# Gate logits as four column-group products gathered by a 0/1 matrix, in a fused attention and two-MoE kernel

**Trace summary.** The page is one execution under the profiler, slowest core; times in us unless marked ns, Lnnn a source line. Parts: engine busy times, 40 slices in busy tenths (PEclk is TensorE's granted clock), DMA queues, the critical chain, the costliest instruction groups (busy, mean ns, idle before and its releaser), DMA issues.

```text
span 821.3 us, 13529 instructions
## 1 busy us (share of the span) xinstructions
PE 773.3 (94%) x4661; PEld 672.1 (82%) x4661; DVE 382.9 (47%) x787; ACT 307.6 (37%) x706; POOL 165.8 (20%) x196
## 2 busy tenths in 40 slices
PE   4888899999999999999999999999999399999999
PEld 3656688888888888999988888888888399888897
DVE  4757655543333465013354546465541422444454
ACT  3655666543443455234431222222220211333343
POOL 5333756421221232100010000000000232121221
PEclk9989999999999999999999999999999699999999
DMA  6645676754445352275665654645640157567730
GB/s 145 175 118 155 182 202 198 209 143 124 131 123 159 102 154 72 82 202 167 187 194 156 185 169 141 199 140 173 189 133 27 39 175 234 193 216 234 227 119 4
DMA packets 101542, 126.78 MB, mean 154 GB/s; under 512 B 15986, under 2 KB 62210, under 8 KB 101480
## 3 DMA queue, kind: packets, MB, share of 16 engines
q1 hardware_dynamic: 98392, 121.33, 50.3%
q0 software_dynamic: 2000, 3.77, 1.4%
q10 hardware_dynamic: 1088, 0.89, 0.5%
HBM read 92.58 MB, written 31.57 MB: 151 GB/s over the span
## 4 chain that ended last, share of the span: by engine, by line
PE 87%; DMA 4%; SPq 4%; issue 2%; DVE 2%; ACT 1%; POOL 0%; POOLq 0%; DVEq 0%; ACTq 0%
PE ps_hid L1439 11%; PE ps_h L1303 9%; PE ps_x L1353 8%; PE ps_x L1355 8%; PE ps_x L1354 8%; PE ps_h L1305 8%; PE ps_h L1304 8%; PE ps_o L1287 6%; PE ps_t L1261 3%; PE ps_y L1450 3%; PE ps_y L1451 3%; PE ps_y L1452 3%; PE ps_s L1246 2%; DMA k<-k_st 2%; PE ps_s L1247 2%
## 5 line engine op out<-in xcount | busy, mean ns | idle before, releaser
L1303 PE MATMUL ps_h<-xh,win_h 128*128 128x384 f32 x384 | 136.5, 355 | 3.4 <-ACT act L838 2.8
L1304 PE MATMUL ps_h<-xl,win_h 128*128 128x384 f32 x384 | 129.0, 336 | 0.0
L1305 PE MATMUL ps_h<-xh,win_l 128*128 128x384 f32 x384 | 129.0, 336 | 0.0
L1353 PE MATMUL ps_x<-wout_h,g_hi 128*128 128x512 f32 x288 | 116.3, 404 | 0.0
L1355 PE MATMUL ps_x<-wout_h,g_lo 128*128 128x512 f32 x288 | 113.0, 392 | 0.0
L1354 PE MATMUL ps_x<-wout_l,g_hi 128*128 128x512 f32 x288 | 112.2, 390 | 0.0
L838 ACT ACTIVATE act<-ps_h 128x384 f32<-128x384 f32 x96 | 47.1, 490 | 150.7 <-PE ps_h L1305 150.7
L968 DVE COPY pt<-ps_t 128x256 f32<-128x256 f32 (+4 forms) x113 | 49.3, 444 | 107.5 <-PE ps_t L1261 107.5
L1439 PEld LDWEIGHTS ps_hid<-rows_t,w_sb 128*128 128x128 f32 x768 | 89.0, 196 | 8.7 <-issue 8.3
L1439 PE MATMUL ps_hid<-rows_t,w_sb 128*128 128x128 f32 x768 | 90.5, 280 | 4.9 <-PE ps_y L1452 4.1
L826 ACT ACTIVATE prob<-ps_s,neg_max 128x128 f32<-128x128 f32 (+2 forms) x144 | 78.3, 546 | 10.4 <-DVE neg_max L962 10.2
(11 more groups left out here) (154 smaller groups left out, 1148.2 us busy)
## 6 DMA issues: line engine op xcount, KB each, us to landing
w_sb<-in_w SPq DMA_DIRECT2D x64, 512.0 KB, 5.3
hidden<-act SPq DMA_DIRECT2D x96, 192.0 KB, 2.4
g_raw<-hidden SPq DMA_DIRECT2D x72, 256.0 KB, 4.3
k_raw<-in_k_t SPq DMA_DIRECT2D x62, 144.0 KB, 3.0
q_raw<-in_q_t SPq DMA_DIRECT2D x32, 144.0 KB, 3.2
x2rows<-x SPq DMA_DIRECT2D x18, 256.0 KB, 2.3
out<-x SPq DMA_DIRECT2D x18, 256.0 KB, 2.6
k<-k_st SPq DMA_DIRECT2D x31, 144.0 KB, 3.0
```

Source lines behind the costliest of these rows:

```text
L1303: e.matmul(dst, win_h[:, f, kc, :], xh[slot][:, kc, :], start=kc == 0, stop=False)
L1304: e.matmul(dst, win_h[:, f, kc, :], xl[slot][:, kc, :], start=False, stop=False)
L1305: last = e.matmul(dst, win_l[:, f, kc, :], xh[slot][:, kc, :], start=False, stop=kc == KC - 1)
L1353: e.matmul(dst, hi, wout_h[:, f, :], start=f == 0, stop=False)
```

**Timings so far.**

| | us |
|---|---|
| median of 3 runs | 817.54 |
| lowest, highest | 816.6, 822.63 |
| the profiled execution's own time | 823.04 |
| its span in the trace | 821.3 |
| TensorE matmul busy | 773.3 (94%) |
| TensorE weight loads busy | 672.1 (82%) |
| VectorE busy | 382.9 (47%) |
| ScalarE busy | 307.6 (37%) |
| GpSimd busy | 165.8 (20%) |

**Reference program.**

```python
attn = softmax(block_causal(q @ k.T / sqrt(64))) @ v          # (4, 8, 576, 64)
x = attn.transpose(0, 2, 1, 3).reshape(2304, 512)
h = x @ w_in                                                  # (2304, 2048)
x2 = maximum(0.01 * h, h) @ w_out                             # (2304, 512)
do = x2 @ w_skip > 0
logits = x2[do] @ w_gate                                      # 8 experts
e = argmax(logits);  gate = softmax(logits)[e]
y[e] = gate * (maximum(x2[do] @ w1[e], 0) @ w2[e])            # F = 1024
out = x2;  out[do] = x2[do] + y
```

**Modification.** The gate weights are padded from 9 to 32 columns and become the stationary operand. Each of the four quarters of x2 (128 features) is multiplied into its own 32 columns of the array, and so its own 32 PSUM partitions, with 128 tokens moving. ScalarE copies the 128 x 128 result to SBUF (`copy_parts`). One piece later a product with a 0/1 matrix, `gather_parts`, turns it back to tokens by partition and sums the four quarters. The logits of a tile are then made after the fourth piece instead of the third. The 0/1 matrix is built on GpSimd with four more `affine_select`. The fill of the tile count is 128 for all experts, where it was 127 for all but the first, so that each expert has at least one tile.

```diff
+GCOL = P // KC
-MAX_TILES = NT + E - 1
+MAX_TILES = NT + E
-        wg = sb("wg", [P, KC, E + 1])
+        wg = sb("wg", [P, KC, GCOL])
+        parts = [sb(f"parts{i}", [P, P]) for i in range(2)]
+        gather_parts = sb("gather_parts", [P, E + 1])
-        N_TABLES = 16
+        N_TABLES = 20
@@ GpSimd
-            e.memset(fill[:, :], float(P - 1)).then_inc(s_tables, 1)
-            e.wait_ge(s_tables, 10)
+            e.memset(fill[:, :], float(P)).then_inc(s_tables, 1)
+            e.memset(gather_parts[:, :], 0.0).then_inc(s_tables, 1)
+            for c in range(KC):
+                e.wait_ge(s_tables, 11 + c)
+                e.affine_select(out=gather_parts[:, :], in_=gather_parts[:, :], compare_op=ALU.not_equal, fill=1.0,
+                                base=-GCOL * c, pattern=[[-1, E + 1]], channel_multiplier=1).then_inc(s_tables, 1)
-            e.memset(fill[:, 0:1], float(P)).then_inc(s_tables, 1)
@@ ScalarE
             def copy_x2t(t):
                 e.wait_ge(s_x2tp, t + 1)
                 if t >= 2:
+                    e.wait_ge(s_part, t - 1)
+                e.activation(x2t[t % 2][:, :, :].rearrange("p k c -> p (k c)"), ps_tr[:, :], ACT.Copy).then_inc(s_x2t, 1)
+
+            def copy_parts(t):
+                e.wait_ge(s_part, t + 1)
+                if t >= 2:
                     e.wait_ge(s_lg, t - 1)
-                e.activation(x2t[t % 2][:, :, :].rearrange("p k c -> p (k c)"), ps_tr[:, :], ACT.Copy).then_inc(s_x2t, 1)
+                e.activation(parts[t % 2][:, :], ps_cnt[:, 0:P], ACT.Copy).then_inc(s_parted, 1)
+                if qd == 2 and t >= 1:
+                    copy_parts(t - 1)
@@ TensorE
-            def logits(t):
-                m, j = divmod(t, TPB)
+            def logit_parts(t):
+
                 e.wait_ge(s_x2t, t + 1)
                 if t == 0:
                     e.wait_ge(s_wg, 16)
+                else:
+                    e.wait_ge(s_parted, t)
+                for c in range(KC):
+                    last = e.matmul(ps_cnt[GCOL * c:GCOL * (c + 1), 0:P], wg[:, c, :], x2t[t % 2][:, c, :],
+                                    start=True, stop=True)
+                last.then_inc(s_part, 1)
+
+            def logits(t):
+                m, j = divmod(t, TPB)
+                e.wait_ge(s_parted, t + 1)
+                if t == 0:
                     e.wait_ge(s_act, N_HID)
+                    e.wait_ge(s_tables, N_TABLES)
                 if m >= 2 and j == 0:
                     e.wait_ge(s_r, ROUTE * (m - 2) + RANK_E)
-                dst = ps_gate[m % 2][:, 16 * j:16 * j + E + 1]
-                for c in range(KC):
-                    last = e.matmul(dst, x2t[t % 2][:, c, :], wg[:, c, :], start=c == 0, stop=c == KC - 1)
-                last.then_inc(s_lg, 1)
+                e.matmul(ps_gate[m % 2][:, 16 * j:16 * j + E + 1], parts[t % 2][:, :], gather_parts[:, :],
+                         start=True, stop=True).then_inc(s_lg, 1)
                 if qd == 2 and t >= 1:
+                    logit_parts(t - 1)
+                if qd == 3 and t >= 1:
                     logits(t - 1)
```

More of the change, by code:

```diff
@@ L242, in build @@
         pad = 2 * FC * KC * P * 4 + 4 * KC * BLK * 4
-        used = 4 * (2 * KC * F + 2 * EC * DM + 2 * TPB * ROW_W + 2 * KC * P) + 6000
+        used = 4 * (2 * KC * F + 2 * EC * DM + 2 * TPB * ROW_W + 2 * KC * P + 2 * P) + 6000
         sb("gap", [P, max(pad - used, 0) // 4 // 16 * 16 + 16])
@@ L331, in build @@
         s_x2t = sem("s_x2t")
+        s_part = sem("s_part")
+        s_parted = sem("s_parted")
         s_lg = sem("s_lg")
@@ L910, in _ @@
             copy_x2t(NT - 1)
+            copy_parts(NT - 1)
             gate_exp(N_BLK - 1)
@@ L1414, in _ @@
             transpose_x2(NT - 1)
+            logit_parts(NT - 1)
             logits(NT - 1)
@@ L1471 @@
         "w_out": c(moe_w_out.reshape(FC, P, DM).transpose(1, 0, 2)),
-        "w_gs": c(np.concatenate([moe2_w_gate, moe2_w_skip[:, None]], axis=1).reshape(KC, P, E + 1).transpose(1, 0, 2)),
+        "w_gs": c(np.concatenate([moe2_w_gate, moe2_w_skip[:, None], np.zeros((DM, GCOL - E - 1), np.float32)],
+                                 axis=1).reshape(KC, P, GCOL).transpose(1, 0, 2)),
         "w1": c(moe2_w1.reshape(E, KC, P, F).transpose(0, 2, 1, 3)),
```

**Effect.** Run time went up by 1.1%.

| | before | after |
|---|---|---|
| median us | 819.95 (4 runs, 816.6 to 822.63) | 829.17 (4 runs, 826.37 to 830.12) |
| profiled execution, us | 823.04 | 829.21 |
| its span, us | 821.3 | 827.1 |
| ratio after / before, 95% | | 1.0109 (1.0055 to 1.0162) |

The changed kernel is slower by about 1%. The kernel before has one more run than the 817.54 us on record were taken from, and its median moved to 819.95. The runs of one kernel spread over 0.5 to 0.7%, so the traces have to say where the time went.

The account below looks back on a forecast made before the run. TensorE was taken to bound the kernel in the stage of the first MoE's second product. Gates saving 3.6 us over 18 tiles, against 4.5 us of new stall in five blocks, gave net +1 us: 818.5 us, range 813.5 to 823.

Parts of the forecast that it names:

- the experts' tiles stay 12 unless a count is an exact multiple of 128: Expert stage: the new fill adds no expert tile, except where an expert's token count is an exact multiple of 128.
- 13 to 14 us for one more tile: Expert stage: price of one more expert tile if a count is an exact multiple of 128.
- the rival for this case, 832 us: Experts: exact multiple of 128 adds one tile, 13 to 14 us, 832 us; slower by over 1% had chance 0.09.
- the stall that the prediction named: TensorE before transposing x2, as logits end one piece later: 0.9 us in five blocks, 4.5 us.
- forecast 3.75: VectorE, after a block's last logits: copy of the next x2 tile ready 3.75 us after them.
- forecast 2.85: TensorE, after a block's last logits: arrives at the x2 transposes after 2.85 us.
- The gain of the column groups: First MoE's second product, TensorE: 0.6 us added against 0.8 removed, 0.2 saved per tile, 3.6 us in all.
- The estimate was 0.3 us: TensorE, per tile: eight passes of 128 columns on four overlapping column groups, 0.3 us instead of 0.9 one after another.
- The gathering product: TensorE, per tile: the product that gathers costs two passes, 0.2 us.
- the 0.1 that was forecast: TensorE, per tile: one more return to the projections costs 0.1 us, the first after a break taking 0.33 against 0.23.
- The prediction's case without a stall, 813.5 us: First MoE's second product: without the new TensorE stall before the x2 transposes, the kernel takes 813.5 us.
- the last tile's chain would come out near zero: Last tile's logits: an added ScalarE hop and a shorter product, together near zero.

**Why the prediction was wrong.**

The forecast was next to no change: 818.5 us, range 813.5 to 823, on a kernel of 817.54. Measured were 829.17 us against 819.95, ratio 1.0109 (1.0055 to 1.0162).

The numbers below come from stages cut out of one trace of each kernel: the projection (the second product of the first MoE, up to its last copy of x2), from there to the experts, the experts to the start of the last `y_out`, and the tail from there to the end of the span. "At equal clock" is a second measure: a straight fit of time against a run's mean granted clock, through 87 runs of six kernels.

**The main cause, of the slower end and of the miss, is in the tail: the new fill makes GpSimd scatter the tile of an expert that has no tokens, +4.2 us.** From the start of the last `y_out` to the end of the span the kernel before takes 1.0 us, and the changed one 5.2 us. With the fill alone changed the projection took as long as before (223.5 us in both), the tail was again 5.2 us, and at equal clock the kernel was 3.6 us slower (standard error 0.4); with the fill put back in the changed kernel the tail was 1.0 us again and the kernel 3.4 us faster (0.65). The eighth expert has 0 tokens. Before, its range of tiles was empty, but the trace has twelve expert tiles on TensorE where the counts give eleven: the loop of the expert ran once. GpSimd has one loop over the total, 11, and did not scatter this tile; the scatter of the tile before it was done in its shade. The fill of 128 turns the total into 12, and now a last scatter must be issued (about 0.9 us from the end of `y_out` to its start), run for 1.0 us and land before the end. It writes nothing of use, as no slot of that tile holds a token.

The step of the prediction that failed is "the experts' tiles stay 12 unless a count is an exact multiple of 128", put at nothing in its sum. The rule was right and was misread twice. Zero is such a multiple, so the exception held here; and the twelve tiles were those of TensorE, while GpSimd had eleven. Its price, 13 to 14 us for one more tile, was wrong too: the engines that compute had been paying for that tile all along. With the eighth expert left out of the kernel before, the time was 810.73 against 821.12 us, one run of each, with eleven tiles; by stages 13.8 us of expert work went and 4.3 us of tail came. Only the scatter was left to be added. That the rival for this case, 832 us, lies near the measured 829.17 is luck: it held the right condition, one wrong price, and a stall and a gain that were both off.

**The second cause is the stall that the prediction named, and it was undersized.** Logits made one piece later make VectorE choose later, in program order ahead of the copy of x2 that TensorE transposes. Forecast were 0.9 us in five blocks, 4.5 us. With the choosing moved behind the copy, the projection took 221.1 us instead of 226.5: 5.4 us, 1.07 per block. Taken alone this is more than the tail; net of the gain of the gates the projection adds 2.9 us. The mechanism was right to the step: after a block's last logits the copy was ready at 3.72 us (forecast 3.75) and TensorE free at 2.82 (forecast 2.85). What the sum of 0.9 left out is small: 0.05 us from the copy to the transposes, and 0.07 us more in the transposes themselves. The waits listed in the table of waits, 4.2 us in five, understate the loss: from one start to the next the five blocks lose 5.0 us before the transposes and 0.3 us in them.

**The gain of the column groups is real by the stages, and was forecast too large.** Forecast was 0.2 us per tile, 3.6 us. Without the stall the projection takes 221.1 us against 223.5 before: 2.4 us, 0.14 for each of the 17 tiles whose logits lie in it. At equal clock the kernel without stall and without the new fill was 1.0 us faster than the one before (standard error 0.4), while its median ratio, 1.0002 (0.9968 to 1.0037), shows no difference. The four groups do overlap: eight passes of 128 columns take 0.35 us to the next start, where the expert passes of the same width take 0.11 each, 0.89 for eight. The estimate was 0.3 us. But ahead of them another 0.09 us goes by (at one tile three projections start from 544.47 on, so at 0.23 us each the next start would be 545.16, and the groups start at 545.25), which the prediction had at nothing. The gathering product costs 0.14 us to the next start, less than the 0.2 of the estimate, and the first projection after it takes 0.32 us instead of 0.23, the 0.1 that was forecast. After the groups the first projection takes 0.34 us, where after the old logits it took 0.31. The Trainium skill, TensorE: Matmul & The Clock Gate, section "Why this matters for your kernels", has 2.38 times for three column groups at 512 columns. The traces here give 0.89 / 0.35, 2.5 times, for four at 128, and 2.0 times with the gap of 0.09 ahead of them.

**The sum by stages.** Projection +2.9 (stall +5.4, gates −2.4), tail +4.2, last copy to experts +0.1, experts +0.8: +8.0 us, of which the profiled execution shows 5.8, as its projection began 2.2 us earlier. The forecast had −3.6 and +4.5, +0.9 us. So 4.2 of the missing 7.1 us are the tail, 0.9 the stall, 1.2 the gain, and 0.9 the two stages behind the projection. At equal clock the runs give +7.3 (standard error 0.6), and, as an estimate, about 1.2 us more: the changed kernel ends with 2.9 us in which TensorE is idle at the lower clock, and that lowers its own mean clock. The median difference of 9.2 us has an interval of about 4.5 to 13.3 us. The prediction's case without a stall, 813.5 us, does not follow from its terms either: 817.54 less 3.6 is 813.9. That the last tile's chain would come out near zero was right (2.6 us from its transposes to its logits' end, 2.4 before).

**What lies in the experts' 0.8 us.** Close to half is the clock. Behind the last copy of x2 TensorE is mostly idle (in the kernel before it is busy for 2.2 of the 12.7 us from 641.8 to 654.5), and the granted clock there is 0.50, the lower of its two levels (1.2 and 2.4 GHz). It rose again at 658.8 us before and at 660.4 after, 4.3 and 5.0 us into the first expert tile. From its start to the next, that tile took 15.24 us before and 15.65 after. In all seven traces what it took beyond the pace of the tiles behind it, 2.15 to 2.71 us, is half of the time that it ran at the lower level, within 0.05 us. So about 0.35 us of the difference comes from the later rise within the tile. That time differs between executions of either kernel (4.3 to 4.7 us in three traces with the old gates, 4.4 to 5.5 in four with the new), and no run ties it to the change.

**What stays open.** The rest, about 0.45 us. Inside the first expert, tiles follow each other 13.18 us apart in all four traces with the new gates and 13.09 us in all three without them; the instructions there are the same, and the difference lies in the second product (0.233 us from one matmul to the next instead of 0.229). The new gates add buffers in SBUF ahead of those of the experts, which may move them; no run tested that. The attention's clock differs from run to run with every kernel, and nothing here explains that either.

**What to carry to other kernels.**

A change that moves a result one step later is priced at its consumers: write down, in program order, what the engine that consumes it must do next, and for whom; here 5.4 us of stall ate a gain of 2.4, and moving the consumer behind the copy gave it all back. Before changing a count that sets loop lengths, work out the counts from the data, and count instructions on each engine in the trace: twelve tiles on one engine and eleven scatters of tiles on another were there to be seen. Where a kernel's runs spread by 0.7% through a stage that the change doesn't touch, cut the traces into stages and compare those. A fit against the mean clock helps as well, unless the change adds idle time, which lowers that mean by itself.

**What was not expected of the hardware and its program.**

- A loop over an empty range, with its bounds in registers, ran its body once on TensorE, VectorE and ScalarE: the kernel before made 12 expert tiles for a total of 11, and leaving out the expert without tokens saved 10.4 us (one run of each).
- The granted clock in the first 120 us varied between executions of the same kind of work on one core, from 0.87 to 1.00 in stretches of 60 us; over 83 runs of five kernels and four of the changed one, 0.001 of a run's mean clock went with 0.70 us.
- A scatter at the very end costs 4.2 us of span, though GpSimd is busy with it for 1.0 us.
- An expert tile that began at the lower clock level took 15.24 us with 4.3 us of it at that level and 15.89 us with 5.5, where its followers took 13.09 and 13.18: half of each microsecond at the lower level was lost.
